# Down factors of the second layer's first tile in 25 stages between VectorE and ScalarE, with six slots for the weights' pieces

## The diff under test

The down sums of steps 9 to 15 are laid out anew. Before, `steps` gives step `k` nine of the 64 VectorE operations, five (six in step 15) between the splits and the third `keep_chain`, four ahead of the last quarter. Now they are cut into 25 stages; a stage has one or two sums, and the low parts of the stage before, so the high parts of one stage are made by ScalarE while VectorE is at something else. A step takes four stages, at four places of each engine's order: two ahead of `chain_sum(k, 2)` on VectorE (on ScalarE one ahead of the third `keep_chain` and one behind it), one ahead of the last leak, one at the step's end. So steps 9 to 14 hold 24 stages and step 15 holds one. The parts go through three buffers in turn instead of four, one for each sum. The pieces of `w_out_b` have six slots (they reach into places that `rows_out` and the old buffers held) instead of four, and are loaded a step earlier. A sum waits for the piece's load, no longer for its split.

```diff
@@ -165,17 +165,28 @@
         return k not in (PER, K_V)
 
     STEPS = 8 * PER
-    FIRST_STEPS, NEXT_STEPS = 5, 4
-
-    def steps(k, group):
-
-        if not PER < k < K_V:
-            return range(0)
-        at = (FIRST_STEPS + NEXT_STEPS) * (k - PER - 1)
-        cut = (at, at + FIRST_STEPS, at + FIRST_STEPS + NEXT_STEPS)
-        if k == K_V - 1:
-            cut = (at, at + FIRST_STEPS + 1, STEPS)
-        return range(cut[group], cut[group + 1])
+
+    def down_sums(stage):
+
+        m, r = divmod(stage, 3)
+        if r:
+            return ((m, 2),) if r == 1 else ((m, 3),)
+        return ((m, 0), (m, 1)) if m < PER else ()
+
+    def down_steps(stage):
+
+        m, r = divmod(stage, 3)
+        lows = (((m - 1, 3),) if m else (), ((m, 0), (m, 1)), ((m, 2),))[r]
+        steps = [("low", at) for at in lows[:1]] + [("sum", at) for at in down_sums(stage)]
+        return steps + [("low", at) for at in lows[1:]]
+
+    STEPS_DONE = {step: n + 1 for n, step in enumerate(
+        step for stage in range(3 * PER + 1) for step in down_steps(stage))}
+
+    def stages(k, place):
+
+        stage = 4 * (k - PER - 1) + place
+        return range(stage, stage + 1) if k > PER and stage <= 3 * PER else range(0)
 
     def products(w):
         return CHAINED if w else PRODUCTS
...
@@ -240,7 +251,8 @@
         parts_two = [split_mem[:, at + 4 * TILE * n:at + 4 * TILE * (n + 1)].rearrange("p (n w t) -> p w n t", n=2, w=2)
                      for at in (14336, 20992) for n in range(2)]
         total = [plain_mem[:, at:at + 3 * HALF] for at in (4608, 7424, 10624, 11392)]
-        down_part = [plain_mem[:, at:at + 512] for at in (7424, 7936, 10624, 11136)]
+        down_part = [plain_mem[:, at:at + 512] for at in (7936, 10624, 11136)]
+        last_piece = [plain_mem[:, at:at + 512] for at in (8576, 9088, 9600, 10112, 5760, 7424)]
         down_sum = [plain_mem[:, at:at + HALF] for at in (11648, 11904)]
         rows_out = [plain_mem[:, at:at + 512] for at in (5760, 7424, 7936, 10624, 11136, 11648)]
         zeros = relu[:, 0, 0:128]
@@ -278,7 +290,7 @@
         consts_here = sem("consts_here")
         qk_here = [sem(f"qk_here{i}") for i in range(2)]
         v_here = [sem(f"v_here{i}") for i in range(2)]
-        piece_here = [[sem(f"piece{b}_here{i}") for i in range(SLOTS)] for b in range(2)]
+        piece_here = [sem(f"piece_here{i}") for i in range(SLOTS)]
         x2_loaded = sem("x2_loaded")
         stored = sem("stored")
         zeroed = sem("zeroed")
...
@@ -323,7 +335,8 @@
         h_under = sem("h_under")
         down_made = sem("down_made")
         down_hi = sem("down_hi")
-        sums_kept = [sem(f"sums_kept{j}") for j in range(4)]
+        last_here = [sem(f"last_here{n}") for n in range(6)]
+        sums_kept = [sem(f"sums_kept{b}") for b in range(3)]
         plain_kept = [sem(f"plain_kept{j}") for j in range(3)]
         w_here = [sem(f"w_here{n}") for n in range(RING)]
         s_sums = sem("s_sums")
...
@@ -472,15 +485,23 @@
                 down, f = PIECES[n]
                 if n >= SLOTS:
                     sp.wait_ge(*split_count(n - SLOTS))
-                if n >= NP + SLOTS:
-                    m, r = divmod(n - NP - SLOTS, 2)
-                    sp.wait_ge(down_made, 8 * m + (2, 7)[r])
-                src = w_out_b[f] if n >= NP else (w_in_a, w_out_a)[down][f]
-                if n == NP:
+                sp.dma_start(piece[:, n % SLOTS, :], (w_in_a, w_out_a)[down][f]).then_inc(piece_here[n % SLOTS], 16)
+
+            def load_last(f):
+
+                if f < SLOTS:
+                    sp.wait_ge(*split_count(NP - SLOTS + f))
+                elif f < 6:
+                    sp.wait_ge(kept, 160)
+                else:
+                    m, r = divmod(f - 6, 2)
+                    sp.wait_ge(*split_count(NP + f - 6))
+                    sp.wait_ge(down_made, STEPS_DONE["sum", (m, (1, 3)[r])])
+                if f == 0:
                     sp.wait_ge(made_lo, NI)
                     for b in range(4):
                         sp.wait_ge(made_stored[b], 16 * made_so_far(NI, b))
-                sp.dma_start(piece[:, n % SLOTS, :], src).then_inc(piece_here[n // NP][n % SLOTS], 16)
+                sp.dma_start(last_piece[f % 6], w_out_b[f]).then_inc(last_here[f % 6], 16)
 
             def early_load_qk(j):
                 for half in range(2):
...
@@ -661,15 +682,17 @@
                 sp.dma_start(down_factors[m, (0, 3, 5)[j]].rearrange("p (w n) -> p w n", w=2),
                              w_out[:, :, f, HALF * h:HALF * (h + 1)].bitcast(F32)).then_inc(plain_kept[j], 16)
 
-            def keep_sums(k, group):
-                for step in steps(k, group):
-                    if step % 8 in (2, 4, 5, 7):
-                        keep_sum(step // 8, (2, 4, 5, 7).index(step % 8))
+            def keep_sums(k, place):
+                for stage in stages(k, place):
+                    for kind, at in down_steps(stage):
+                        if kind == "low":
+                            keep_sum(*at)
 
             def keep_sum(m, j):
 
-                sp.wait_ge(down_made, 8 * m + (3, 5, 6, 8)[j])
-                sp.dma_start(down_factors[m, (2, 6, 4, 1)[j]], down_part[j]).then_inc(sums_kept[j], 16)
+                sp.wait_ge(down_made, STEPS_DONE["low", (m, j)])
+                n = 4 * m + j
+                sp.dma_start(down_factors[m, (2, 6, 4, 1)[j]], down_part[n % 3]).then_inc(sums_kept[n % 3], 16)
 
             def load_down(q):
 
...
@@ -684,9 +707,9 @@
                         sp.wait_ge(pair_down, K_V - 2)
                     else:
                         sp.wait_ge(rows_done, 2 * NOB)
-                if v == 0:
-                    for j in range(4):
-                        sp.wait_ge(sums_kept[j], 16 * (c + 1))
+                if v == 0 and i in (2, 6, 4, 1):
+                    n = 4 * c + (2, 6, 4, 1).index(i)
+                    sp.wait_ge(sums_kept[n % 3], 16 * (n // 3 + 1))
                 sp.dma_start(w_ring[q % RING].bitcast(F32), down_factors[c, i]).then_inc(w_here[q % RING], 16)
 
             def next_down(q):
...
@@ -707,11 +730,10 @@
                     load_factor(k, n)
             for k in range(1, K_V):
                 w, c = divmod(k, PER)
-                if k > PER + 1:
-                    m = k - PER - 2
-                    for n in range(NP + SLOTS + 2 * m, NP + SLOTS + 2 * m + 2):
-                        if n < NP + NF:
-                            load_piece(n)
+                if PER < k < K_V - 2:
+                    m = k - PER + (1 if k < K_V - 3 else 2)
+                    load_last(2 * m)
+                    load_last(2 * m + 1)
                 if 1 <= c < 3 and 1 <= w < NW - 1:
                     load_x2(w + 1, c - 1)
                 for q in range(7):
@@ -723,22 +745,24 @@
                                 load_raw(m + 1, part)
                     if k + 2 < NK:
                         load_factor(k + 2, q)
-                    if q == 3:
-                        keep_sums(k, 0)
+                    if q in (0, 2, 3, 6):
+                        keep_sums(k - (q == 0), (0, 2, 3, 6).index(q) - 1 if q else 3)
+                    if k == K_V - 4 and q == 6:
+                        load_last(NF - 4)
+                        load_last(NF - 3)
                 if 1 <= k < 3:
                     load_x2(1, k - 1)
                 if k == 3:
                     store(NS - 1)
                 if k == PER - 1:
-                    for n in range(NP, NP + SLOTS):
-                        load_piece(n)
+                    for f in range(SLOTS):
+                        load_last(f)
                 if k == PER:
                     for e in range(NOB):
                         keep_x2(e)
                 if w == 1:
                     for j in range(3):
                         keep_plain(c, j)
-                    keep_sums(k, 1)
             for k in range(K_V, NK):
                 tile, c = divmod(k - K_V, PER)
                 if 1 <= c < 3 and tile < NV - 1:
...
@@ -1362,15 +1390,18 @@
                     act.wait_ge(f_used, turn(v, (1, 3)[n], PER - 1) + 1)
                 act.activation(to[:, 2 * HALF:3 * HALF], rows_bank[bank + 1][:, 0:HALF], ACT.Copy).then_inc(total_kept, 1)
 
-            def down_high(g):
-
-                m, at = divmod(g, 8)
-                if at in (0, 1, 3, 6):
-                    j = (0, 1, 3, 6).index(at)
-                    act.wait_ge(down_made, g + 1)
-                    if m:
-                        act.wait_ge(sums_kept[j], 16 * m)
-                    act.activation(down_part[j][:, 0:HALF].bitcast(F32R), down_sum[j == 1], ACT.Copy).then_inc(down_hi, 1)
+            def down_high(m, j):
+
+                n = 4 * m + j
+                act.wait_ge(down_made, STEPS_DONE["sum", (m, j)])
+                if n >= 3:
+                    act.wait_ge(sums_kept[n % 3], 16 * (n // 3))
```

(86 more changed lines are left out.)

## The computation

```python
def _attn_ref(q, k, v):                    # 4 batches, 8 heads, 576 positions, head size 64
    scores = scale * np.matmul(q, k.transpose(0, 1, 3, 2))
    mask = (rel >= 0) & (rel < 64)
    scores = np.where(mask, scores, -1000000000.0)
    attn = np.exp(scores - np.max(scores, axis=-1, keepdims=True))
    attn = attn / (np.sum(attn, axis=-1, keepdims=True) + 1e-09)
    return np.matmul(attn, v)

def _moe_ref(x, w_in, w_out, s, b):        # first layer
    r = np.maximum(x @ w_in, 0.0)
    return (s * (r * r) + b) @ w_out

def _moe2_ref(x, w_in, w_out, alpha):      # second layer
    h = x @ w_in
    g = np.maximum(h, 0.0) + alpha * np.minimum(h, 0.0)
    return g @ w_out
```

## Where the time went without the edit

| | before |
|---|---|
| time, median of 3 runs | 849.28 us (848.26 to 849.35) |
| the profiled execution | 848.4 us, its span 846.6 us |
| TensorE matmul busy | 829.0 us (98%) |
| TensorE weight load busy | 787.1 us (93%) |
| VectorE busy | 572.3 us (68%) |
| ScalarE busy | 485.9 us (57%) |
| DMA | 192.73 MB, 228 GB/s |
| granted clock of TensorE, mean | 0.998 |

### One profiled run, no edit

The page is one execution under the profiler, slowest core; times in us unless marked ns, Lnnn a source line. Parts: engine busy times, 40 slices in busy tenths (PEclk is TensorE's granted clock), DMA queues, the critical chain, the costliest instruction groups (busy, mean ns, idle before and its releaser), DMA issues. The chain is left out here.

```text
span 846.6 us, 16709 instructions
## 1 busy us (share of the span) xinstructions
PE 829.0 (98%) x5894; PEld 787.1 (93%) x5894; DVE 572.3 (68%) x1360; ACT 485.9 (57%) x1128; POOL 14.7 (2%) x30
## 2 busy tenths in 40 slices
PE   8999999999999999999999999987999999999998
PEld 7999999999999999999999978776899999999998
DVE  6776676667766476667779565667666768566664
ACT  7666555565555354544455656556566676566663
POOL 5000000000000000000000000000000000000000
PEclk9999999999999999999999999999999999999999
DMA  6744468875444632778767897766899888888453
GB/s 232 265 158 144 119 207 297 282 240 204 160 162 149 220 118 75 279 244 304 234 221 247 277 322 253 240 228 212 286 397 317 251 245 262 285 265 252 151 170 129
DMA packets 110081, 192.73 MB, mean 228 GB/s; under 512 B 11056, under 2 KB 37168, under 8 KB 110000
## 3 DMA queue, kind: packets, MB, share of 16 engines
q1 hardware_dynamic: 110000, 191.68, 68.6%
HBM read 136.59 MB, written 55.05 MB: 226 GB/s over the span
## 5 line engine op out<-in xcount | busy, mean ns | idle before, releaser
L910 PE MATMUL hid<-split_mem 128*128 128x384 f32 x1302 | 253.3, 336 | 10.6 <-ACT plain_mem L1302 8.8
L910 PEld LDWEIGHTS hid<-split_mem 128*128 128x128 f32 x1302 | 222.5, 188 | 22.3 <-issue 17.6
L842 PE MATMUL hid<-split_mem 128*128 128x384 f32 (+2 forms) x780 | 147.2, 337 | 0.0
L872 PE MATMUL acc<-split_mem,w_out 128*128 128x384 f32 x768 | 145.1, 337 | 0.0
L842 PEld LDWEIGHTS hid<-split_mem 128*128 128x128 f32 x780 | 133.3, 188 | 2.5 <-issue 2.4
L872 PEld LDWEIGHTS acc<-split_mem,w_out 128*128 128x128 f32 x768 | 133.1, 188 | 1.2 <-issue 0.2
L936 PE MATMUL acc<-split_mem,w_out 128*128 128x512 f32 x192 | 68.7, 391 | 0.0
L1880 DVE SCALAR_TENSOR_TENSOR plain_mem<-plain_mem 128x384 f32<-128x384 f32 x72 | 39.9, 555 | 39.6 <-ACT plain_mem L1321 39.4
L1651 DVE SCALAR_TENSOR_TENSOR plain_mem<-plain_mem,consts 128x384 f32<-128x384 f32 x64 | 39.5, 618 | 40.0 <-ACT plain_mem L1206 39.7
L1206 ACT ACTIVATE plain_mem<-hid 128x384 f32<-128x384 f32 x64 | 31.4, 490 | 52.5 <-PE hid L842 51.6
L1849 DVE TENSOR_TENSOR plain_mem<-hid,plain_mem 128x384 f32<-128x384 f32 x72 | 40.0, 556 | 30.0 <-ACT plain_mem L1302 15.3
(11 more groups left out here) (163 smaller groups left out, 1268.6 us busy)
## 6 DMA issues: line engine op xcount, KB each, us to landing
split_mem<-factors_scratch SPq DMA_DIRECT2D x224, 256.0 KB, 3.8
w_out<-down_scratch SPq DMA_DIRECT2D x112, 256.0 KB, 3.1
factors_scratch<-plain_mem SPq DMA_DIRECT2D x88, 256.0 KB, 2.8
plain_mem<-in_qk SPq DMA_DIRECT2D x15, 640.0 KB, 5.2
plain_mem<-in_v SPq DMA_DIRECT2D x18, 512.0 KB, 4.2
down_scratch<-plain_mem SPq DMA_DIRECT2D x32, 256.0 KB, 3.0
plain_mem<-in_w_in_a SPq DMA_DIRECT2D x24, 256.0 KB, 3.3
factors_scratch<-split_mem SPq DMA_DIRECT2D x24, 256.0 KB, 3.1
```

The source lines that it names most:

```text
L842: mm = pe.matmul(hid[f % 2][:, at], w_in[:, f, wi, dc, :], x[t % 2][:, xi, dc, at], start=(dc == 0 and n == 0), stop=(dc == ND - 1 and n = ...
L872: mm = pe.matmul(acc[dc][:, 0:TILE], w_out[:, wi, f, dc * 128:(dc + 1) * 128], g[:, f % 2, gi, :], start=(f == 0 and n == 0), stop=(f == N ...
L910: mm = pe.matmul(product_bank(k, n)[:, 0:TILE], ring[k % 2][:, n, wi, cc * 128:(cc + 1) * 128], xc[n][:, xi, cc * TILE:(cc + 1) * TILE], s ...
```

## Timing with the edit

New time over old: 1.0022, so close to no change.

| | before | after |
|---|---|---|
| time, median | 848.68 us (848.26 to 850.08, 10 runs) | 850.76 us (849.06 to 852.78, 10 runs) |
| ratio to before | | 1.0022, 95% interval 1.0011 to 1.0032 |
| span of the profiled execution | 846.6 us | 849.6 us |
| granted clock of TensorE, mean | 0.998 | 0.993 |

The change made the kernel slower by 0.22%, about 2 us. In the changed kernel the third `keep_chain` copy is L1330, the sums of products L1881, the high part of a down sum L1399, the sum L1996, its low part L2002; SyncE issues the parts' stores at L695, the stores of plain blocks at L682, the loads of pieces at L504, of x at L559, of factors at L619.

The account below looks back on a forecast made before the run. TensorE was taken to bound the kernel: 10.6 us idle less about 4 that stay gives 6.6, plus about 1.5 for the clock, less 1 for late stores: gain 7, so 842.3 us, between 839 and 847.

Parts of the forecast that it names:

- 1 us for late stores: 480 to 600 us: 1 us taken off the gain for stores that land late and hold the three shared buffers.
- just in time: ScalarE's third keep_chain copy comes about 1.2 us earlier in the six middle steps, nearly 4 us earlier in the last.
- the price of a stage ahead of VectorE's sum: VectorE's sum holds up the next product 0.7 to 1.1 us in three steps, 1.6 last, 0.2 elsewhere; about 4 stay.
- What bounds the stretch: 480 to 600 us: TensorE bounds the kernel and stands idle 10.6 us, mostly waiting for ScalarE's third keep_chain copy.
- The last step, relieved: Last step: copy nearly 4 us earlier, shortening the 4.1 us bubble; the sum then holds up the product 1.6 us.
- strongest way to the other side: ScalarE waits at each high part for a store, 0.5 us at 25 stages: 853 us; slower given 0.05.
- The clock: Last 20 us window before 600 us: with the last bubble short, the dip of 0.09, about 1.5 us, may go.

## Review

### Why the prediction was wrong

The forecast was 7 us less, 842.3 us; the kernel took 850.76 us instead of 848.68, 2 us more. The main cause of its being slower is that stores of sums landed late and held the three shared buffers: with a fourth buffer and nothing else changed it took 846.62 us, 4 us less and below the kernel before. The forecast was missed by 8.5 us, and these stores, for which it had taken off 1 us, are about 3 of them. The larger part of the rest is that 10.5 us of TensorE's idle time stayed even without them, where the forecast left about 4. Three steps of the forecast failed: 1 us for late stores, a copy on ScalarE that comes "just in time", and the price of a stage ahead of VectorE's sum.

**What bounds the stretch: right, and worth more than forecast.** The forecast took the gain from TensorE's 10.6 us of idle time between 480 and 600 us, and no other stretch. Moving the side work in this stretch, with a fourth buffer, took that idle time to 2.2 us and the kernel to 835.37 us, 13 us below the one before. That is more than 8.4 us of idle time, because the clock's dip went too and each stop of TensorE costs about 0.24 us beside its idle time.

**The last step, relieved: right.** The forecast had the bubble of 4.1 us in step 15, and the clock's dip beside it, shrink. The window from 580 to 600 us went from 15.94 us busy at 0.91 to 17.03 at 1.00, and the wait that stayed was 1.86 us, where the forecast had 1.6.

**Stores that land late: taken off at 1 us, worth about 4. This is the main cause of the outcome.** The forecast named the mechanism, as its strongest way to the other side, but priced it as half a microsecond at each of 25 stages and held it unlikely. What happened is two long waits: ScalarE stood 5.63 us in step 10 and 3.25 us in step 13 before a high part whose buffer a store still held, and TensorE, whose copy stood behind it, 4.60 and 2.29 us (0.57 and 0.67 in the same places with a fourth buffer). The store of a step's last stage, which before the change was issued ahead of the next step's loads, is issued by SyncE only behind them, 2.8 us after its data were ready, and in step 10 it landed 8.61 us later. With three buffers and only that store issued ahead of the loads the kernel took 845.78 us; with the x load ahead of the store cut from 768 to 128 KB the store landed 4.17 us after its issue, the wait in step 10 vanished and the one in step 13 stayed. The Trainium skill (DMA: Bandwidth & Descriptors, "Queues, rings and completion order") states that a DMA engine consumes the descriptors of a ring in order; the trace agrees, as the store's 8.61 us fell to 4.17 when less was issued ahead of it. The number of buffers was not the cause by itself: in the order of the kernel before three buffers took 848.99 us, 0.07% more than four, within the measurement.

**The clock: forecast to give 1.5 us back, it took more.** After the wait of 4.60 us the next six matmuls took 2.26 us instead of 1.28, and the window's granted clock was 0.83. The windows of 20 us below 1.00 add up to 0.17 + 0.05 + 0.03, 5.0 us of lost clock, against 1.8 before. This belongs to the store waits: with the fourth buffer only the 1.8 us of the last window were left, and with the store issued first none. The profiled executions with three and with four buffers differ by 5.0 us (spans of 849.6 and 844.6): 2.8 us are idle time, 2.2 us busy time of TensorE.

**"The copy comes just in time": wrong, 3.7 us of waits.** The forecast had the third copy of a product out of PSUM on ScalarE, after which TensorE may use the product's bank again, come 1.2 us earlier in the middle steps and cost nothing. Even with four buffers TensorE waited for it six times, 0.34 to 0.70 us: a high part still stands ahead of it and waits for VectorE's sum, for 1.64 us in step 13. With the second stage already moved, putting those high parts behind the copy took the kernel from 842.60 to 838.95 us, though part of the idle time only moved to the waits for VectorE.

**The second stage ahead of VectorE's sum: seen, but too small.** The forecast said that 4 us of waits stay there; its own terms, 0.7 to 1.1 us in three steps, 1.6 in the last and 0.2 in each of three others, add up to 4.3 to 5.5. Without the stores' disturbance they were 6.9 us, in six steps: 1.15 to 1.22 us in the three, 1.88 in the last, and 0.51 and 0.95 in two of the others. Moving that stage behind the sum, into the gap ahead of the leak, was worth 3.4 us by itself; and the factor sums of 0.95 us, moved into another gap, 2.4 us at the end.

The last two together are 10.6 us of waits where the forecast had 4, as many as before the change (9.9): laid out in stages, but with a piece of each still ahead of the copy and of the sum, the down steps saved nothing of TensorE's idle time; the stores then made the kernel slower. Moving the old groups without cutting them is worse: the old groups of five, put behind copy and sum in the kernel before, took 856.71 us. What the six slots for pieces and their earlier loads did was not measured alone.

### What to carry to other kernels

For each instruction that TensorE waits for, look at what stands ahead of it in its engine's order and what that waits for in turn; a small operation ahead of it brings in its own wait, here an 8.61 us store. When buffers become fewer, follow each from its last write, through the place of its store in the issuing queue with the bytes ahead of it, to its next use, in each step and not on the average. Work split for a gap must be put into the gap: moving the same operations from ahead of the sum to behind it took 3.4 us off. Count TensorE's stops as well as its idle time: here each cost about 0.24 us more than the idle time shows.

### What was not expected of the hardware

The time of one kernel also spread more when it had long waits: twelve runs of the kernel with three buffers and only the second stage moved lay between 844.42 and 850.36 us, with mean clocks of 0.993 to 0.997, and five runs of the best one between 834.99 and 835.68, at 0.999 to 1.000.
